# Gated linear attention and two layers of experts: another order of a pair's stages in the attention

## The edit

TensorE takes the values in two halves, one for each head, with the decays of the next pair between them, and then the state part. Scores, carries and increments of the next pair come after that, so increments move from the head of a pair to the tail of the one before. VectorE makes the product of the first head before qg and that of the second after it, then the states, then the outputs of the same pair, not those of the pair before. The sigmoid of the first half of the output gates moves from the second pair to the start of ScalarE's program, and the load of these gates goes ahead of the loads of the pairs. Of the zero pads, qz of the first pair and the two row tiles go from GpSimd to VectorE; GpSimd starts with qk of the first pair, then the selection tile `picks`. The identity is made earlier, and TensorE starts with four constants made instead of sixteen. In the gates' chain er is computed ahead of the decays' low part.

```diff
--- before.py
+++ after.py
@@ -117,7 +117,7 @@
         sel_built, sel_ready, ends_mm, ends_ready = (sem(n) for n in ("sel_built", "sel_ready", "ends_mm", "ends_ready"))
         decay_mm, carry_mm, state_zero = sem("decay_mm"), sem("carry_mm"), sem("state_zero")
         acol_mm, acol_ready = sem("acol_mm"), sem("acol_ready")
-        pads, zeros, ys_clear = sem("pads"), sem("zeros"), sem("ys_clear")
+        pads, pads_qz, zeros, ys_clear = sem("pads"), sem("pads_qz"), sem("zeros"), sem("ys_clear")
         qk_in = [sem(f"qk_in{n}") for n in range(2)]
         v1_done, qg_done, vw_done, o_ready = sem("v1_done"), sem("qg_done"), sem("vw_done"), sem("o_ready")
         sel_done = sem("sel_done")
@@ -296,11 +296,15 @@
 
             sp.dma_start(fg[:, :], f_g).then_inc(in_gates, 16)
             sp.dma_start(ig[:, :], i_g).then_inc(in_gates, 16)
-            for i in range(2):
-                sp.wait_ge(pads, 2 * i + 2)
-                load_transposed(i, i)
-                load_by_position(i, i)
-                load_output_gates(i * OG, (i + 1) * OG)
+            load_output_gates(0, OG)
+            sp.wait_ge(pads, 1)
+            sp.wait_ge(pads_qz, 1)
+            load_transposed(0, 0)
+            load_by_position(0, 0)
+            sp.wait_ge(pads, 3)
+            load_transposed(1, 1)
+            load_by_position(1, 1)
+            load_output_gates(OG, PAIRS)
             for i in range(2, PAIRS):
 
                 sp.wait_ge(s_mm, i - 1)
@@ -363,27 +367,26 @@
 
         @block.gpsimd
         def _(pool):
-            pool.memset(reset[:, :], 1.0).then_inc(consts, 1)
-            pool.wait_ge(consts, 1)
-            pool.memset(reset[:, 0:S:P], 0.0).then_inc(consts, 1)
-            for tile in (decay_rows, carry_rows):
-                pool.memset(f32(tile[:, :]), 0.0).then_inc(rows_zero, 1)
+            pool.memset(qk[0][:, :, :], 0.0).then_inc(pads, 1)
             pool.memset(picks[:, :], 0.0).then_inc(sel_built, 1)
             for n in range(2):
                 pool.wait_ge(sel_built, n + 1)
                 pool.affine_select(out=picks[:, :], in_=picks[:, :], compare_op=ALU.not_equal, fill=1.0, base=-32 * n,
                                    pattern=[[-1, BH]], channel_multiplier=1).then_inc(sel_built, 1)
-
+            pool.memset(reset[:, :], 1.0).then_inc(consts, 1)
+            pool.wait_ge(consts, 1)
+            pool.memset(reset[:, 0:S:P], 0.0).then_inc(consts, 1)
             for n in range(2):
-                pool.memset(qz[n][:, :, :, :], 0.0).then_inc(pads, 1)
-                pool.memset(qk[n][:, :, :], 0.0).then_inc(pads, 1)
                 pool.memset(v1[n][:, :, :, D:D1], 1.0)
+            pool.memset(qz[1][:, :, :, :], 0.0).then_inc(pads, 1)
+            pool.memset(qk[1][:, :, :], 0.0).then_inc(pads, 1)
             pool.memset(ident[:, :], 0.0).then_inc(consts, 1)
+            pool.wait_ge(consts, 3)
+            pool.affine_select(out=ident[:, :], in_=ident[:, :], compare_op=ALU.not_equal, fill=1.0, base=0,
+                               pattern=[[-1, P]], channel_multiplier=1).then_inc(consts, 1)
             pool.memset(before[:, :], 1.0).then_inc(consts, 1)
             pool.memset(reset96[:, :], 1.0).then_inc(consts, 1)
-            pool.wait_ge(consts, 5)
-            pool.affine_select(out=ident[:, :], in_=ident[:, :], compare_op=ALU.not_equal, fill=1.0, base=0,
-                               pattern=[[-1, P]], channel_multiplier=1).then_inc(consts, 1)
+            pool.wait_ge(consts, 6)
             pool.affine_select(out=before[:, :], in_=before[:, :], compare_op=ALU.is_gt, fill=0.0, base=0,
                                pattern=[[1, P]], channel_multiplier=-1).then_inc(consts, 1)
             pool.memset(reset96[:, 0:E1 * NT:NT], 0.0).then_inc(consts, 1)
@@ -470,6 +473,7 @@
             act.wait_ge(sel_built, 3)
             act.activation(pick[:, :], picks[:, :], ACT.Copy).then_inc(sel_ready, 1)
             act.activation(pick_wide[:, :, :], picks[:, :].unsqueeze(2).to_broadcast([P, BH, HB]), ACT.Copy).then_inc(sel_ready, 1)
+            output_gates(0, OG)
             act.wait_ge(rows_zero, 2)
             act.wait_ge(decay_ready, 1)
             act.activation(decay_rows[0:BH, :], dc[:, :], ACT.Copy).then_inc(decay_hi, 1)
@@ -502,7 +506,6 @@
                                              bias=acol[:, c, 2 * i + h:2 * i + h + 1])
                     ins.then_inc(exp_done, 1)
                 if i == 1:
-                    output_gates(0, OG)
                     output_gates(OG, PAIRS)
 
 
@@ -607,6 +610,9 @@
                 dve.wait_ge(s, count[0])
 
 
+            dve.memset(qz[0][:, :, :, :], 0.0).then_inc(pads_qz, 1)
+            for tile in (decay_rows, carry_rows):
+                dve.memset(f32(tile[:, :]), 0.0).then_inc(rows_zero, 1)
             dve.wait_ge(in_gates, 32)
             link(dve.tensor_tensor_scan(mrow[:, :], fg[:, :], ig[:, :], NEG, ALU.add, ALU.max))
             link(dve.tensor_tensor(dd[:, 1:S], fg[:, 1:S], mrow[:, 0:S - 1], ALU.add))
@@ -614,16 +620,15 @@
             link(dve.tensor_tensor(dd[:, 1:S], dd[:, 1:S], mrow[:, 1:S], ALU.subtract))
             link(dve.tensor_copy(first[:, :], dd[:, 0:S:P]))
             link(dve.memset(dd[:, 0:S:P], 0.0))
+            link(dve.tensor_tensor(er[:, :], ig[:, :], mrow[:, :], ALU.subtract))
             dve.wait_ge(consts, 2)
             dve.tensor_tensor_scan(dc[:, :], reset[:, :], dd[:, :], 0.0, ALU.mult, ALU.add).then_inc(decay_ready, 1)
             dve.wait_ge(decay_ready, 1)
             dve.tensor_tensor(gr[:, :].rearrange("p (c t) -> p c t", c=CH), dc[:, :].rearrange("p (c t) -> p c t", c=CH),
                               first[:, :].unsqueeze(2).to_broadcast([BH, CH, P]), ALU.add).then_inc(carry_sum, 1)
+            dve.tensor_tensor(er[:, :], er[:, :], dc[:, :], ALU.subtract).then_inc(acol_ready, 1)
             dve.wait_ge(decay_hi, 1)
             dve.tensor_tensor(decay_rows[32:32 + BH, :], dc[:, :], f32(decay_rows[0:BH, :]), ALU.subtract).then_inc(decay_lo, 1)
-            link(dve.tensor_tensor(er[:, :], ig[:, :], mrow[:, :], ALU.subtract))
-            link(dve.tensor_tensor(er[:, :], er[:, :], dc[:, :], ALU.subtract))
-            dve.sem_inc(acol_ready, 1)
             dve.wait_ge(acol_mm, 1)
             dve.tensor_copy(acol[:, :, :], psM[:, 0:CH * BH].rearrange("p (c n) -> p c n", c=CH)).then_inc(acol_ready, 1)
             dve.memset(psC[:, 0:2 * (CH - 1) * D1], 0.0).then_inc(state_zero, 1)
@@ -647,11 +652,11 @@
                     dve.wait_ge(att_y, i - 1)
                 dve.tensor_tensor(qg[par][:, :], qT[par], psD[:, 0:S], ALU.mult).then_inc(qg_done, 1)
 
-            def mults(i, par):
-                dve.wait_ge(s_mm, i + 1)
-                for h in range(2):
-                    dve.wait_ge(sel_done, 2 * i + h + 1)
-                    dve.tensor_tensor(PM[par][:, h], psS[:, :, h, :], E[par][:, h], ALU.mult).then_inc(pm_done, 1)
+            def mults(i, h, par):
+                if h == 0:
+                    dve.wait_ge(s_mm, i + 1)
+                dve.wait_ge(sel_done, 2 * i + h + 1)
+                dve.tensor_tensor(PM[par][:, h], psS[:, :, h, :], E[par][:, h], ALU.mult).then_inc(pm_done, 1)
 
             def states(i, par):
 
@@ -683,14 +688,13 @@
             dve.sem_inc(hl_done[0], H_CREDIT)
             for i in range(PAIRS):
                 par = i % 2
+                mults(i, 0, par)
                 carried(i, par)
-                mults(i, par)
-                if i >= 1:
-                    if i == 1:
-                        dve.wait_ge(o_ready, 2)
-                    outputs(i - 1)
+                mults(i, 1, par)
                 states(i, par)
-            outputs(PAIRS - 1)
+                if i * B % PAIRS == 0:
+                    dve.wait_ge(o_ready, i * B // PAIRS + 1)
+                outputs(i)
             dve.wait_ge(y_chain, 4 * PAIRS)
             dve.sem_inc(x_done, 1)
 
@@ -899,7 +903,7 @@
         def _(pe):
             pe.sem_inc(y_mm[0], YMM_CREDIT)
 
-            pe.wait_ge(consts, 16)
+            pe.wait_ge(consts, 4)
             pe.wait_ge(acol_ready, 1)
             for c in range(CH):
                 ins = pe.transpose(psM[:, c * BH:(c + 1) * BH], er[:, c * P:(c + 1) * P], ident[0:BH, 0:BH])
@@ -945,9 +949,7 @@
             ins.then_inc(ends_mm, 1)
             carries(0)
 
-            for i in range(PAIRS):
-                par = i % 2
-
+            def increments(i, par):
                 if i == 0:
                     pe.wait_ge(ends_ready, 1)
                 else:
@@ -959,31 +961,38 @@
                         ins = pe.matmul(psC[h * HB:(h + 1) * HB, at:at + D1], kn[par][:, c, h * D:h * D + HB], vw[h][:, c, :],
                                         start=True, stop=True, skip_group_check=True)
                 ins.then_inc(dc_mm, 1)
+
+            def values(i, h, par):
+                if h == 0 and i >= 1:
+                    pe.wait_ge(y_read, i)
```

(29 more changed lines are left out.)

## The computation

```python
def _attn_ref(q, k, v, i_gate, f_gate, o_gate):      # (2, 8, 768, 40), gates (2, 8, 768)
    B, H, S, D = q.shape
    C = zeros((B, H, D, D)); n = zeros((B, H, D)); m = full((B, H), -1e30)
    for t in range(S):
        m_new = np.maximum(f_gate[:, :, t] + m, i_gate[:, :, t])
        f_stab = np.exp(f_gate[:, :, t] + m - m_new)
        i_stab = np.exp(i_gate[:, :, t] - m_new)
        m = m_new
        C = f_stab * C + i_stab * outer(v_t, k_t)
        n = f_stab * n + i_stab * k_t
        o = 1.0 / (1.0 + np.exp(-o_gate[:, :, t]))
        y[:, :, t] = o * (C @ q_t) / np.maximum(np.abs(n @ q_t), 1.0)
    return y

def reference(**kwargs):
    x = attention, transposed to (1536, 320)
    x = _moe_ref(x, ...)      # 8 experts, noisy top 2, 320 -> 1024 -> 320
    return _moe2_ref(x, ...)  # 4 experts, all of them, weighted by domain_probs
```

## Baseline

| | value |
|---|---|
| runs, us | 788.34, 791.93, 791.95 |
| profiled execution, us | 794.1 |
| its span, us | 792.2 |
| TensorE matmul busy | 702.9 us, 89% |
| weight load busy | 629.0 us, 79% |
| VectorE busy | 397.1 us, 50% |
| ScalarE busy | 284.2 us, 36% |
| GpSimd busy | 111.1 us, 14% |
| mean granted clock of TensorE | 0.924 |
| values, L971 | x192, 32.4 us busy, 12.2 us idle before, for yt of VectorE |

### Its profile

One profiled execution on the slowest core, in us unless ns is written; L12 is line 12 of the kernel. 1 busy time (PEld: TensorE's weight loads), 2 busy tenths in 40 slices (PEclk: granted clock), 3 DMA queues, 4 the chain that ended last, 5 costly groups with the idle time before them and its releaser, 6 DMA issues.

```text
span 792.2 us, 11007 instructions
## 1 busy us (share of the span) xinstructions
PE 702.9 (89%) x4020; PEld 629.0 (79%) x4021; DVE 397.1 (50%) x612; ACT 284.2 (36%) x464; POOL 111.1 (14%) x137
## 2 busy tenths in 40 slices
PE   2898989148899999999973999999999999999997
PEld 1787875038898899989863889889889889889897
DVE  5535352776455446446533554554554554544532
ACT  3723111405344435435421433433433433423411
POOL 6322110253110110110005010010110000100000
PEclk9977678557999999999995999999999999999999
DMA  5724526138455436445015634333433414423000
GB/s 147 194 76 109 151 79 235 65 91 263 121 161 167 131 115 185 147 107 180 33 35 161 196 95 120 113 101 112 146 94 120 113 60 118 143 69 116 0 0 33
DMA packets 32565, 93.11 MB, mean 118 GB/s; under 512 B 4848, under 2 KB 14832, under 8 KB 32528
## 3 DMA queue, kind: packets, MB, share of 16 engines
q1 hardware_dynamic: 25040, 76.23, 32.8%
q0 software_dynamic: 3264, 11.15, 5.2%
q10 hardware_dynamic: 4224, 5.24, 1.8%
HBM read 79.49 MB, written 13.11 MB: 117 GB/s over the span
## 4 chain that ended last, share of the span: by engine, by line
PE 82%; DVE 7%; DMA 3%; issue 3%; POOL 2%; ACT 2%; DVEq 0%; SPq 0%; ACTq 0%; POOLq 0%
PE pY L1064 11%; PE pY L1066 11%; PE pY L1065 11%; PE pH L1051 9%; PE pH L1052 9%; PE pH L1053 9%; PE pH L1056 4%; PE pH L1054 4%; PE psYa L971 4%; PE psS L914 4%; DMA kv<-in_kv_n 2%; PE pT L1032 2%; DVE PM L654 1%; PE psF L996 1%; PE pT L1033 1%
## 5 line engine op out<-in xcount | busy, mean ns | idle before, releaser
L542 ACT ACTIVATE h_hi<-pH 128x512 fp32r<-128x512 f32 x160 | 95.9, 599 | 294.1 <-PE pH L1056 294.1
L807 DVE SCALAR_TENSOR_TENSOR h_lo<-pH,h_hi 128x512 fp32r<-128x512 f32 x160 | 110.5, 691 | 177.8 <-ACT h_hi L542 176.6
L1064 PE MATMUL pY<-w_hi,h_hi 128*128 128x320 f32 x608 | 189.1, 311 | 3.0 <-DVE h_lo L807 2.6
L1066 PE MATMUL pY<-w_hi,h_lo 128*128 128x320 f32 x608 | 187.7, 309 | 0.0
L1065 PE MATMUL pY<-w_lo,h_hi 128*128 128x320 f32 x608 | 187.7, 309 | 0.0
L1051 PE MATMUL pH<-x_hi,w_hi 128*128 128x512 f32 (+2 forms) x324 | 128.4, 396 | 9.6 <-issue 6.1
L1052 PE MATMUL pH<-x_lo,w_hi 128*128 128x512 f32 (+2 forms) x324 | 124.8, 385 | 0.0
L1053 PE MATMUL pH<-x_hi,w_lo 128*128 128x512 f32 (+2 forms) x324 | 124.4, 384 | 0.0
L1064 PEld LDWEIGHTS pY<-w_hi,h_hi 128*128 128x128 f32 x608 | 114.4, 188 | 11.8 <-issue 5.6
L640 DVE TENSOR_TENSOR w_lo<-stage,w_hi 128x1024 fp32r<-128x1024 f32 (+1 forms) x80 | 108.5, 1359 | 26.1 <-ACT w_hi L487 26.0
L1065 PEld LDWEIGHTS pY<-w_lo,h_hi 128*128 128x128 f32 x608 | 114.3, 188 | 4.2
(11 more groups left out here) (181 smaller groups left out, 630.3 us busy)
## 6 DMA issues: line engine op xcount, KB each, us to landing
stage<-in_w SPq DMA_DIRECT2D x40, 640.0 KB, 3.9
stage<-in_w SPq DMA_DIRECT2D x40, 512.0 KB, 3.6
stage<-in_w SPq DMA_DIRECT2D x40, 256.0 KB, 3.9
results_by_slot<-acc ACTq DMA_DIRECT2D x8, 640.0 KB, 3.7
qk<-in_qk_t SPq DMA_DIRECT2D x16, 240.0 KB
kv<-in_kv_n SPq DMA_DIRECT2D x8, 480.0 KB
results_by_slot<-acc SPq DMA_DIRECT2D x6, 640.0 KB, 9.4
qz<-in_qk_t SPq DMA_DIRECT2D x16, 120.0 KB
```

Of the source, the lines that this page charges most:

```text
L542: act.activation(HH[s % 2][:, :], pH[s % 2][:, :], ACT.Relu).then_inc(hh_done[layer], 1)
L807: dve.scalar_tensor_tensor(out=HL[s % 2][:, :], in0=pH[s % 2][:, :], scalar=0.0, in1=f32(HH[s % 2][:, :]), op0=ALU.max, op1=ALU.subtract). ...
L1064: pe.matmul(y[:, 0:XD], hh, wh, start=(f == 0), stop=False)
L1066: return pe.matmul(y[:, 0:XD], hl, wh, start=False, stop=(f == NF - 1))
```

## Expected

TensorE's own work was taken to bound the attention's pair loop once VectorE's outputs left its cycle. Savings of 19 us in the loop, 2 at the start and 3 from the sigmoids made 24 us: 792 to 768 us, range 758 to 782.

## Measured

Change in run time: -4.2%.

The kernel after takes 757.36 us (median of 4 runs, 754.9 to 758.86) beside 790.85 us of the kernel before on the same chip: ratio 0.9578, 95% interval 0.9541 to 0.9614. That is 33.5 us, 4.2% faster, and just under the predicted range.

What follows compares the result with a forecast made beforehand.

Steps and rivals of the forecast that it cites:

- the mechanism on the path: In the attention's pair loop, the outputs' read leaves the cycle between TensorE and VectorE and runs under the next scores.
- The loop's term: Attention's pair loop: about 10.6 us a pair where one took 13.3 us, 19 us saved.
- the better case: Pair loop: TensorE's clock stays near 1.00, about 4 us a pair saved, 28 us over 7 pairs.
- The idle of 1.4 us goes for certain: Pair loop: TensorE's idle of 1.4 us a pair vanishes whatever the clock does.
- About 9.1 us a pair at the full clock: Pair loop: TensorE hardly idles, so its own work bounds a pair, about 9.1 us at the full clock.
- I weigh the first a little above the second: Pair loop: clock near 1.00 (28 us saved) held slightly likelier than a falling clock (10 us); 19 us taken.
- 7 pairs: Pair loop: the number of pairs over which about 4 us each was to save 28 us.
- the 3 us of the sigmoids: First pair: the first gates' sigmoids leave the place where outputs of pair 0 waited for them, 3 us saved.
- The falls follow the idle: Pair loop: falls of TensorE's granted clock follow its idle, the reason for weighing the clock near 1.00 higher.
- the earlier loads and gates: Start: loads of pair 0 go out about 6 us earlier, but VectorE's gates' chain bounds the first decays; 2 us saved.

## Review

### Why the prediction was wrong

The forecast was 768 us with a range of 758 to 782; the kernel took 757.4. The direction and the mechanism on the path were right. The loop's term was sized too small: a pair was put at 10.6 us, a mean between two cases of TensorE's granted clock, and it measured 8.47 us, since the better case came about in full.

**Main cause of the gain.** A pair of heads took 13.3 us and now takes 8.47 us; over the six turns from the second pair's values to the last one's that is 28.9 of the 36.7 us between the profiled executions. With only the new start, the old order ran one pair at the full clock, in 9.96 us. So of 4.8 us per pair about 1.5 us are overlap, VectorE's outputs no longer standing between two stages of TensorE, and 3.3 us are the clock: over the same 40 us of the pair loop it was 0.76 of the full one before and 0.98 after, 1.00 up to the last pair. The change was made in the order of work; two thirds of what it gave in the loop came as clock. What in the new order keeps the clock up is shown only in part, below.

**The pieces.** With the loop's new order alone the kernel took 766.9 us, with the start alone 786.7, with both 757.4. With the state part put back behind the next scores, and all else new, it took 796.8 us, more than the 790 before the change. So without the early state part the loop's gain is gone: it is what lets the outputs run under the next scores. With the outputs a turn later the kernel took 773.7 us, 16 us more, and with the decays beside the scores 774.0 us, 17 us more. Each was measured by taking one piece out of the whole; they don't add up, since the whole loop is worth 24 us, and no piece was tried alone in the old order.

**"The idle of 1.4 us goes for certain."** Right: 9.96 us a pair in the old order and 8.47 in the new one, both at the full clock, are 1.5 us apart.

**"About 9.1 us a pair at the full clock."** Too long by 0.6 us. It was read as the time from the values of pair 0 to the end of the decays two pairs on, 9.0 us, with waits and overlaps of neighbouring stages in it. The chain of waits sums to 8.47 us: 1.50 + 0.78 + 1.26 + 1.15 + 2.63 + 0.35 + 0.71, with 0.08 between. That VectorE's work hides under it was right: TensorE's longest wait in these pairs was under 0.1 us.

**"I weigh the first a little above the second": 10.6 us a pair, 19 us saved.** This is the step that failed. Two cases stood side by side, a clock near 1.00 (28 us saved) and a clock that keeps falling (10 us saved), and their mean was forecast as the likeliest. The full clock came in every pair but the last, a pair took 8.47 us, and the six turns saved 28.9 us. Had the better branch been taken as it stood (28 us, and 5 at the start), the sum would have been 759 us, at the edge of the range, which began at 758; with 8.47 us a pair over seven pairs it would have been 753 us.

**"7 pairs."** The 28 us of the better branch and the 28.9 us measured agree by luck. The 9.1 us were 0.6 us a pair too many, and seven pairs were counted where only six turns had taken 13.3 us. The turn of pair 0 had taken 11.9 us, and its gain was in the sum a second time, as the 3 us of the sigmoids.

**"The falls follow the idle."** Half right. With 1.4 us of idle per pair put into the new order the profiled execution kept the full clock from the second pair on and lost only the gap (10.1 us a pair; 767.6 to 779.2 us over its runs), while TensorE was busy 85%, less than before the change. With 2.1 us of idle it took 790.7 us at a clock of 0.79, and with the same gap filled with useless matmuls 774.5 us (short) and 776.8 us (long) at 1.00. So a longer idle does bring it down, and filling it holds it. But with no added idle, only the decays moved beside the scores, TensorE was busy 97% and the clock 0.81. So idle is one cause of the falls and not the only one; what the other is was not isolated. One reading, that a fall follows a long stretch without decays, scores or carries, whatever fills it, does not hold for all runs: with 56 short matmuls as the filler such a stretch was as long as with the empty gap, and the clock stayed at 1.00; and with the old order's gap nearly filled by long ones it still fell in some pairs. The Trainium skill, "TensorE: Matmul & The Clock Gate", section "HAM oscillation", describes a loop that is throttled anew in every turn by waits of 3 to 5 us; here the clock fell in most turns with waits of 2.1 us. The Trainium skill, "TensorE: Matmul & The Clock Gate", section "A second HAM failure mode", says of another kernel that frequent small idles between groups of matmuls made the clock swing at the cost of throughput. The trace of the old order agrees, 0.76 with no wait above 1.4 us in the steady pairs; that of the new order with 1.4 us of idle in each pair does not, 1.00 over the same 40 us.

**The start.** Forecast 2 us for the earlier loads and gates and 3 us for the sigmoids. The first values started 2.4 us earlier. The turn of pair 0 became 3.4 us shorter with the whole change and 1.9 us (11.9 to 10.0) with the new start alone, so the sigmoids were worth 1.9 us and the rest was the loop's overlap. What was missed is that the start is worth more beside the new loop: with the old start and the new loop the kernel took 9.5 us more than with both parts. The first pair of its trace took 13.4 us in place of 8.5; its clock was at the lower level, and its outputs, held up by the late sigmoids, began 1.8 us after its state part had ended. Which of the two cost more is open. That the early start keeps the clock up is not shown: with the early start and the outputs a turn later the first pair ran at the lower level as well, and in the kernel before, with the late start, it ran at the full one.

**Left open.** Why the clock falls in one pair and not in the next of the same kind. In the old order with long matmuls in its gap it fell in some pairs and stayed up in others with the same work. Four runs of the new order with the gap of 1.4 us lay between 767.6 and 779.2 us, at mean clocks of 0.955 to 0.941; only the fastest was traced. Part of such differences does not come from the attention at all: with 16 short matmuls in that gap the profiled execution was 6 us longer than without them, all of it in a wait of TensorE ahead of the first expert, 8.8 us in place of 2.1, whose cause is open.

### What to carry over

When the granted clock of a stage is well below 1.00, price the change at both levels from rows at each, forecast the likelier one and not the mean, and let the range reach past both; the sum at the full clock is TensorE's own chain, added up piece by piece. Here an order in which the reader of an accumulator works under the next independent matmuls gave 1.5 us a pair by overlap and 3.3 us by the clock on top, and it needed the decays between the two halves of the values: without that the kernel took 774.0 us in place of 757.4. Compare two executions stage by stage before explaining their totals, since a wait behind the changed stage can hide half of a gain. A useless matmul in an unavoidable gap is a cheap test of whether the clock is the cost: here it turned 790.7 us into 774.5.

### What the runs showed of the hardware

- The busy share of TensorE does not tell its clock. Over the same 40 us it was 1.00 at 85% busy (a 1.4 us gap in each pair) and 0.81 at 97% busy (the decays beside the scores).
- A gap 0.7 us longer in each of 7 pairs cost about 17 us (773.9 to 790.7 us), and the clock over the 40 us was 0.79 in place of 1.00. With the gap filled by matmuls without use it was 1.00 again.
- A scan on VectorE over 16x768 fp32 took 3.19 us while GpSimd subtracted two tiles of the same size (1.80 us), and 1.75 us without it. Work moved to GpSimd was paid back on the chain that it was to relieve. The Trainium skill, "GPSIMD Engine Reference", section "Specifications", says that the two engines share SBUF interfaces and contend when VectorE's instruction has two inputs in SBUF; this scan has, and the trace agrees.
- 16 bf16 matmuls of 80 columns took about 0.6 us together (56 of them 2.17 us), far less than the 1.4 us that they were meant to fill.
